# Attention's slot read in a three-part kernel: the weights of the sum held in the array, four heads side by side

### What does this kernel compute?

```python
def attention(x, state):                      # x [8,8,512,64], state [8,8,32,64]
    scores = softmax(x @ state.T / 8)         # each row over the 32 slots
    xread = scores @ state                    # [8,8,512,64]
    scores2 = softmax(state @ x.T / 8)        # each slot over the 512 rows
    sread = scores2 @ x                       # [8,8,32,64]   <- the part that changes
    return concat([xread, sread], axis=2)

x = attention(...).transpose(0, 2, 1, 3).reshape(8 * 544, 512)
# mixture of 8 experts: best expert by x @ w_gate, weight softmax * sigmoid(x @ w_output_gate)
# y = weight * relu(x @ w1[e]) @ w2[e]
# dense layer: g(y @ w_in) @ w_out, with g(h) = 0 | (h+1)^2/4 | h
```

### What does the change do?

The slot sum swaps its operands. Before, the `x` of two heads (128 columns) was held in the array and the probabilities were streamed: heads were paired, and half of each result (one head's `x` with the other head's probabilities) was not used. Now each head's 32 columns of probabilities are held, at its own 32 of the array's columns, and that head's 64 columns of `x` are streamed, so four heads stand side by side and nothing unused is computed. The result has slots on the partitions; VectorE copies it to `s_now`, TensorE turns it with one 128x128 transpose, and VectorE copies it to `sT`. Features in `sT` now lie in another order, so the gates' weights are loaded once more in that order (`gate_by_half`), and the last transposes write to strided places.

```diff
             def copy_slots(b):
                 dve.wait_ge(sread_made, b + 1)
-                for q in range(2):
-                    last = nc.vector.tensor_copy(
-                        sT[q * D:(q + 1) * D, :, bass.ds(NS * b, NS)],
-                        pC[q * D:(q + 1) * D, 0:RANKS].rearrange("p (j q n) -> p j q n", q=2, n=NS)[:, :, q, :])
-                last.then_inc(sread_copied, 1)
+                if b:
+                    dve.wait_ge(sT_made, b)
+                nc.vector.tensor_copy(s_now[:, :], SLOTS).then_inc(s_copied, 1)
+
+            def copy_turned_slots(b):
+                dve.wait_ge(sT_made, b + 1)
+                nc.vector.tensor_copy(sT[:, :, bass.ds(NS * b, NS)], SLOTS_TURNED.rearrange("p (k n) -> p k n", n=NS)
+                                      ).then_inc(sread_copied, 1)
...
                 maxima(s, par)
                 copy_slots(b)
+                copy_turned_slots(b)
                 find(r, par, CH, ROUTE * r + 6, ranks(CH))
...
-            def slots_rows(other, half):
-
-                for j in (2 * half, 2 * half + 1):
-                    wide = pairs_wide(j)
-                    for c in range(CH):
-                        last = nc.tensor.matmul(pC[:, j * 2 * NS:(j + wide) * 2 * NS], xin[other][:, c, 2 * j:2 * j + 2, :],
-                                                p2[:, c, j * 2 * NS:(j + wide) * 2 * NS],
-                                                start=(c == 0), stop=(c == CH - 1))
+            def slots_rows(other, g):
+
+                for c in range(CH):
+                    for i in range(HALF):
+                        h = g * HALF + i
+                        last = nc.tensor.matmul(slots_of(g)[NS * i:NS * (i + 1), :], p2[:, c, NS * h:NS * (h + 1)],
+                                                xin[other][:, c, h, :], start=(c == 0), stop=(c == CH - 1))
                 return last
+
+            def turn_slots(b):
+                pe.wait_ge(s_copied, b + 1)
+                nc.tensor.transpose(SLOTS_TURNED, s_now[:, :], ident[:, :]).then_inc(sT_made, 1)
...
                 read_rows(b, 0)
+                turn_slots(b)
                 read_rows(b, 1)
                 pe.wait_ge(sread_copied, b + 1)
                 pe.wait_ge(slots_found, r + 1)
                 read_rows(b, 2)
...
+                if b == 4:
+                    for n, w in enumerate((w_gate, w_ogate)):
+                        for g in range(2):
+                            sp.dma_start(gate_by_half[g * D:(g + 1) * D, :, n, :],
+                                         w[g * DM // 2:(g + 1) * DM // 2, :].rearrange("(k d) e -> d k e", d=D)
+                                         ).then_inc(gate_by_half_loaded, 16)
...
-                    at = (t * KD + k) * P
-                    last = nc.tensor.transpose(pC[:, at:at + P], sT[:, k, t * P:(t + 1) * P], ident[:, :])
+                    to = pC[:, t * DM:(t + 1) * DM].rearrange("p (g k d) -> p g k d", g=2, k=KD)[:, :, k, :]
+                    last = nc.tensor.transpose(to, sT[:, k, t * P:(t + 1) * P], ident[:, :])
```

More of the change, by code:

```diff
@@ L131, in build @@
         gate_w = sb(early, "gate_w", [P, KD, 2, E])
+        gate_by_half = sb(early, "gate_by_half", [P, KD, 2, E])
+        s_now = sb(early, "s_now", [P, 2 * D])
         zero = sb(early, "zero", [P, DM])
@@ L215, in build @@
         sread_made = sem("sread_made")
+        s_copied = sem("s_copied")
+        sT_made = sem("sT_made")
+        gate_by_half_loaded = sem("gate_by_half_loaded")
         sread_copied = sem("sread_copied")
@@ L312, in bank, with slots_of @@
             return area[n // 2][:, n % 2 * NB:(n % 2 + 1) * NB]
+        def slots_of(g):
+            return bank(4)[:, g * D:(g + 1) * D]
+        SLOTS = bank(4)[:, 0:2 * D]
+        SLOTS_TURNED = bank(4)[:, 2 * D:2 * D + P]
         def ranks(n):
@@ L1131, in _ @@
             copy_slots(0)
+            copy_turned_slots(0)
             read_out(0, 0, 1, None)
@@ L1163, in _ @@
             choose(r, 0, 2 * B)
+            copy_slots(B - 1)
             x_lo(0, place=0)
-            copy_slots(B - 1)
+            copy_turned_slots(B - 1)
             dve.wait_ge(ranks_made, 1)
@@ L1681, in _ @@
             read_rows(0, 0)
+            turn_slots(0)
             read_rows(0, 1)
@@ L1709, in _ @@
             pe.wait_ge(xlo_done, 1)
+            pe.wait_ge(gate_by_half_loaded, 64)
             for t in range(ST):
@@ L1712, in _ @@
                     last = nc.tensor.matmul(SLOT_LOGITS[:, t * G8:(t + 1) * G8], sT[:, k, t * P:(t + 1) * P],
-                                            over(gate_w[:, k, :, :].rearrange("p n e -> p (n e)"), 8),
+                                            over(gate_by_half[:, k, :, :].rearrange("p n e -> p (n e)"), 8),
                                             start=(k == 0), stop=(k == KD - 1))
```

### What does the profiler show before the change?

The page is one execution under the profiler, slowest core; times in us unless marked ns, Lnnn a source line. Parts: engine busy times, 40 slices in busy tenths (PEclk is TensorE's granted clock), DMA queues, the critical chain, the costliest instruction groups (busy, mean ns, idle before and its releaser), DMA issues.

```text
span 1316.0 us, 20248 instructions
## 1 busy us (share of the span) xinstructions
PE 1303.1 (99%) x6381; PEld 1087.3 (83%) x6382; DVE 952.5 (72%) x2036; ACT 409.9 (31%) x641; POOL 383.7 (29%) x212
## 2 busy tenths in 40 slices
PE   8999999999999999999999999999999999999998
PEld 7898888888788888888888888888888888888887
DVE  4667879898898989957777576675775766757444
ACT  3455322222222222322222222222222222222232
POOL 2377472876580839370010100100101001001010
PEclk9999999999999999999999999999999999999999
DMA  6856555765873646630010100100101001000000
GB/s 162 251 165 187 161 140 135 181 150 168 165 165 107 171 120 218 188 113 17 16 41 17 40 17 17 40 16 8 40 16 40 16 16 40 16 8 32 1 33 16
DMA packets 104584, 113.54 MB, mean 86 GB/s; under 512 B 49232, under 2 KB 68688, under 8 KB 104016
## 3 DMA queue, kind: packets, MB, share of 16 engines
q1 hardware_dynamic: 62928, 64.57, 18.3%
q10 hardware_dynamic: 35136, 30.42, 9.3%
q0 software_dynamic: 6464, 17.86, 3.6%
HBM read 69.80 MB, written 43.02 MB: 86 GB/s over the span
## 4 chain that ended last, share of the span: by engine, by line
PE 96%; DMA 2%; SPq 1%; ACTq 0%; issue 0%; ACT 0%; DVE 0%
PE area L1852 28%; PE area L1866 28%; PE area L1801 16%; PE area L1756 16%; PE area L1540 2%; PE area L1570 2%; DMA xin<-in_x 1%; PE area L1560 1%; SPq L383 1%; PE area L1527 1%; PE area L1587 1%; PE area L1594 0%; DMA st_diag<-in_state 0%; PE area L1579 0%; ACTq L372 0%
## 5 line engine op out<-in xcount | busy, mean ns | idle before, releaser
L1852 PE MATMUL area<-ys,W 128*128 128x512 f32 (+1 forms) x1728 | 394.1, 377 | 0.0
L1866 PE MATMUL area<-W,gs 128*128 128x512 f32 x1632 | 393.5, 389 | 0.0
L1852 PEld LDWEIGHTS area<-ys,W 128*128 128x128 f32 x1728 | 313.5, 188 | 61.0
L1866 PEld LDWEIGHTS area<-W,gs 128*128 128x128 f32 x1632 | 305.3, 188 | 62.8 <-DVE gs L1422 0.2
L1323 DVE STREAM_TRANSPOSE area<-hrow 32x256 f32<-32x256 f32 x576 | 262.5, 456 | 38.5 <-ACT hrow L785 29.8
L860 ACT ACTIVATE gate<-gate,half_col 128x512 f32<-128x512 f32 (+1 forms) x144 | 100.7, 700 | 376.4 <-DVE gate L1412 374.7
L1801 PE MATMUL area<-W,hs 128*128 x888 | 210.0, 392 | 1.1 <-issue 1.1
L1412 DVE TENSOR_SCALAR gate<-area 128x512 f32<-128x512 f32 (+1 forms) x144 | 95.3, 662 | 159.3 <-PE area L1852 159.1
L662 POOL DMA_INDIRECT out<-orow,out_row x32 | 30.8, 963 | 592.5 <-ACT orow L876 504.2
L1756 PE MATMUL area<-W,xs 128*128 x864 | 201.9, 389 | 0.0
L1801 PEld LDWEIGHTS area<-W,hs 128*128 128x128 f32 x888 | 164.8, 188 | 41.8 <-issue 8.2
(11 more groups left out here) (218 smaller groups left out, 801.5 us busy)
## 6 DMA issues: line engine op xcount, KB each, us to landing
stage<-in_moe_w SPq DMA_DIRECT2D x64, 256.0 KB, 5.1
stage<-in_moe_w SPq DMA_DIRECT2D x16, 1024.0 KB, 7.9
sorted_y<-ytile ACTq DMA_DIRECT2D x38, 256.0 KB
tile_y<-ytile ACTq DMA_DIRECT2D x38, 256.0 KB
xtile<-slot_x ACTq DMA_DIRECT2D x144, 64.0 KB
yrow<-sorted_y SPq DMA_DIRECT2D x32, 256.0 KB, 2.7
xin<-in_x SPq DMA_DIRECT2D x60, 128.0 KB, 3.1
stage<-in_moe_w_in SPq DMA_DIRECT2D x4, 1024.0 KB, 5.5
```

Source lines behind the costliest of these rows:

```text
L1852: last = nc.tensor.matmul(HIDDEN[n % 2][:, 0:width], wq[:, wp, :], ys[par][:, yp, k, 0:width], start=(k == 0 and wp == HI and yp == HI), s ...
L1866: last = nc.tensor.matmul(SUMS[a], gs[n % 2][:, gp, a * P:(a + 1) * P], W[:, q // 2 + 2, wp, at:at + DM], start=(n == 0 and gp == HI and w ...
```

### What were the times without the change?

| | before |
|---|---|
| median of 3 runs | 1315.16 us |
| the profiled execution's own time | 1317.73 us |
| its span | 1316.0 us |
| TensorE (PE) busy, whole span | 1303.1 us (99%) |
| VectorE (DVE) busy | 952.5 us (72%) |
| GpSimd (POOL) busy | 383.7 us (29%) |
| slot sums L1570 in the chain that ended last | 2% |
| row reads L1560 in that chain | 1% |
| slot copies L1054, 16 of them (VectorE) | 4.6 us in all |
| idle of TensorE between 20 and 160 us for loads of `xin` (L1527) | 2.7 us in all, 1.5 the longest |
| granted clock of TensorE | 1.0 in every stretch |

### What did the forecast say?

TensorE was taken to set attention's pace, with GpSimd stopping steps near 14.2 us. Six steps at 1.4 us plus about 3 us for first and last batch, less 0.5, gave 11 us gained: 1304 us, range 1298 to 1311.

### Faster or slower?

Change in run time: -0.27%.

The changed kernel takes 1312.02 us, the median of 15 runs (1310.91 to 1315.58), beside 1315.8 us for the kernel before in 15 runs of the same sessions. The ratio is 0.9973, with a 95% interval of 0.9965 to 0.9981: about 3.8 us faster. The forecast was 11 us, with a range of 1298 to 1311 us.

A forecast was written before the change was run, and what follows sets the result against it.

The forecast's parts named there:

- The price of the narrow sums: Slot sums in attention: 33 ns per record, 2.1 us a batch, perhaps about 1.2 with four side by side.
- The strongest way to the other side: Slot sums: narrow matmuls do not overlap, 125 ns each, 8.0 us a batch instead of 4.0; near 1347 us; slower: 0.06.
- Six steps at 1.4 us each: Attention: each of six full steps, from one turning of the probabilities to the next, gains 1.4 us.
- the cover of the loads: Attention steps: the load of half of x, released only by the slot sum, has less cover in a shorter step.
- GpSimd's 14.2 us: Attention steps: GpSimd's scatters, passes over probabilities and weight split stop the steps near 14.2 us.
- a load of 5.37 us: Attention, one step: the load of half of x took 5.37 us and is released only by the slot sum.
- 3 us from the first and last batch, less 0.5 for the end: Attention's first and last batch together gain about 3 us, less 0.5 us for the end.
- The later parts start earlier: Parts after attention: bound by TensorE, they simply start earlier.
- TensorE's own saving: Attention: TensorE sheds 1.8 to 2.7 us per batch, 14 to 21 us in all, extra transpose included.
- the forecast's 0.13 us: Attention: the extra transpose costs TensorE 0.13 us per batch.

### Why the forecast of 11 us was wrong

The forecast had four parts: TensorE sets the pace of attention and the slot sums get cheaper by about 2 us a batch; six full steps keep 1.4 us each of that; the first and last batch together give 3 us, less 0.5 for the end; everything behind starts earlier by as much. The measured gain is 3.8 us (1315.8 to 1312.02, ratio 0.9973, 0.9965 to 0.9981): the direction was right, and the gain of over 0.2% that was given a chance of 0.88 came true narrowly. In the two profiled executions the six steps gave 2.9 us less than forecast and the two ends of attention 3.0 us less, so two causes of about equal size stand against the forecast.

**Main cause.** The changed kernel's steps are bound by the loads of x, not by TensorE. With two buffers a load can be requested only when the slot sum has freed its half. In one step, from the second release to the second transposes of x it took about 7.5 us (61.8 to 69.28) where it had taken 5.7 (65.0 to 70.7). The narrow sums free the two halves 1.7 us apart instead of 2.8, the second four requests stand behind the first four on one queue, and the last of them left it 4.7 us after the release instead of 2.6. With a third buffer alone the changed kernel takes 1304.13 us and the kernel before 1312.83: the same change is then worth 8.7 us, and a step of the changed kernel takes 13.80 us instead of 14.99. With the extra transpose left out instead, the time stayed (1313.21 us) and TensorE's wait for x rose from 6.9 to 12.6 us.

**The price of the narrow sums: right, even cautious.** The forecast took 33 ns per record from the form that holds 64 columns, and named 125 ns as the way to lose. Measured: 20 ns, 10.3 us in place of 32.0. The strongest way to the other side did not occur.

**Six steps at 1.4 us each: this step failed.** They gave 0.92 (15.91 to 14.99). The forecast named the cover of the loads as a danger but let GpSimd's 14.2 us be the limit. GpSimd's limit is real and lies near 14.0, but it is seen only with a third buffer, where steps take 13.8 to 14.0 us; taking most of the weight split away brought them to 13.66. The row that spoke was in the forecast: a load of 5.37 us on the queue, released by the slot sum. Release, line of requests, landing and the work up to the next release form a loop. Before the change it was about as long as the step: the 2.7 us that TensorE already waited for x said so, and with a third buffer the old kernel's steps went from 15.91 to 15.39 us.

**3 us from the first and last batch, less 0.5 for the end: this step failed too.** The first interval gained 1.5 us; the end lost 2.0 (15.33 to 17.32). The old sums, 3.8 us long there, had hidden GpSimd's division of the last probabilities. The new ones take 1.1 us, TensorE stood 2.29 us, and behind this hole 16 gate matmuls took 3.67 instead of 2.03 us at a lower granted clock. With the division ahead of four scatters in GpSimd's order the stretch took 14.75 us, the clock stayed at 1.0, and the kernel took 1310.15 us. With the third buffer as well it took 1300.82 us, 1.1% below the kernel before and 12.0 us below the old kernel with a third buffer: the gain that was forecast was there, behind two waits.

**The later parts start earlier: right.** From the first expert matmul to the end every version took 1167 to 1169 us.

**TensorE's own saving** was less than the busy time says. The sums' 21.7 us, less eight transposes at the forecast's 0.13 us, should shorten a step by 2.6 us. With the waits for x gone on both sides, the extra transpose moved out of the way and most of the weight split left out, steps took 13.63 us against 15.5 in the old kernel with three buffers: 1.9 us. The two timelines account for the missing 0.7. Busy times count the overlap of each group with the next; from start to start the sums of a step went from 3.51 to 1.16 us, 2.35 saved instead of 2.7. Each half now begins 0.1 us later behind the turning ahead of it (0.20 a step), the transpose takes 0.11, the scores start 0.11 later and the row reads take 0.04 more. In the changed kernel as it is the price was larger: its eight transposes took 2.4 us and the row reads around them 2.8 us more than before, where the forecast had 1.0 us in all. These 2.8 us stand as six gaps of 0.47 us ahead of a batch's third row read, which waits for VectorE; VectorE now has two copies of the slots to make first, with TensorE's transpose between them. That was not on the path while x was late: with the transpose left out the kernel got no faster.

**Open.** The profiled execution of the changed kernel reached its first turning 1.2 us later than before (23.68 against 22.52), with a granted clock of 0.91 in the first 20 us; ten other versions with the change reached it at 21.4 to 22.3 us, so this is not put down to the change. Whether the line of requests or only the late release makes the loads late was not separated: requesting half of them from ScalarE's queue let large transfers overtake them and took 1340.11 us.

### What carries over to other kernels?

Before counting on a faster instruction, follow what it releases: if its end frees a buffer for a load that the next step needs, add up release, requests, landing and the work up to the next release, and compare this loop with the step. A loop as long as the step caps the gain at once, and a third buffer is the test and the cure. And look for what ran in the shadow of the work that is removed: another engine's operation that was hidden there becomes a hole, and a hole of TensorE can cost its clock as well.

### What did the runs show of the hardware?

- One request for a load of x (128 KB in pieces of 256 bytes) occupied the queue of SyncE for 0.63 us (median), so eight in line take about 5 us, and the last one starts some 4.4 us after the first; from its issue to its landing it takes 3.1 us (median) more.
